# Clustered attention and two dense blocks: similarities three heads ahead, second weights and first sums earlier

**Trace summary.** The page is one execution under the profiler, slowest core; times in us unless marked ns, Lnnn a source line. Parts: engine busy times, 40 slices in busy tenths (PEclk is TensorE's granted clock), DMA queues, the critical chain, the costliest instruction groups (busy, mean ns, idle before and its releaser), DMA issues.

```text
span 758.2 us, 13145 instructions
## 1 busy us (share of the span) xinstructions
PE 746.8 (98%) x4374; PEld 680.5 (90%) x4374; DVE 521.6 (69%) x778; ACT 522.7 (69%) x1049; POOL 543.9 (72%) x488
## 2 busy tenths in 40 slices
PE   8999999999999799999999999999999999999997
PEld 7899999999889699999999999998898988989896
DVE  6889889989996657685457866565666654455442
ACT  5788888788787777877787787764555546445433
POOL 6446658879838969787768979766987676765730
PEclk9999999999999899999999999999999999999999
DMA  7577677678661411121211312122121224212102
GB/s 204 132 177 177 160 185 187 142 187 201 153 167 36 124 61 56 58 90 63 70 57 56 98 56 70 56 78 77 55 70 57 81 73 142 68 56 85 42 29 84
DMA packets 43475, 76.19 MB, mean 100 GB/s; under 512 B 8560, under 2 KB 14928, under 8 KB 43408
## 3 DMA queue, kind: packets, MB, share of 16 engines
q1 hardware_dynamic: 43264, 75.05, 36.3%
q10 hardware_dynamic: 144, 0.30, 0.1%
HBM read 47.64 MB, written 4.67 MB: 69 GB/s over the span
## 4 chain that ended last, share of the span: by engine, by line
PE 66%; POOL 1%; DMA 1%; DVE 1%; ACT 0%; issue 0%; SPq 0%; ACTq 0%
PE s_ps L1334 10%; PE s_ps L1335 10%; PE s_ps L1336 10%; PE pt_ps L1390 3%; PE pt_ps L1391 3%; PE pt_ps L1389 3%; PE s_ps L1391 2%; PE pt_ps L1357 2%; PE s_ps L1357 2%; PE s_ps L1356 2%; PE s_ps L1390 2%; PE pt_ps L1356 2%; PE s_ps L1389 2%; PE pt_ps L1358 2%; PE s_ps L1358 2%; PE pt_ps L1367 1%
## 5 line engine op out<-in xcount | busy, mean ns | idle before, releaser
L645 POOL TENSOR_TENSOR a_lo<-w_in_raw,a_hi 128x512 fp32r<-128x512 f32 x96 | 124.2, 1306 | 58.3 <-ACT a_hi L902 58.0
L1334 PE MATMUL s_ps<-b_hi,a_hi 128*128 128x384 f32 x448 | 152.5, 340 | 3.8 <-DVE u L1137 1.8
L1335 PE MATMUL s_ps<-b_lo,a_hi 128*128 128x384 f32 x448 | 152.4, 340 | 0.0
L1336 PE MATMUL s_ps<-b_hi,a_lo 128*128 128x384 f32 x448 | 151.8, 339 | 0.0
L651 POOL TENSOR_TENSOR w_out_lo<-w_out_raw,w_out_hi 128x512 fp32r<-128x512 f32 x64 | 87.6, 1368 | 56.5 <-ACT w_out_hi L909 56.4
L1151 DVE TENSOR_TENSOR hid_lo<-hid,hid_hi 128x384 fp32r<-128x384 f32 x128 | 115.3, 920 | 2.9 <-ACT hid_hi L890 2.2
L1053 DVE TENSOR_TENSOR p_lo<-pt_ps,p_hi 128x512 fp32r<-128x512 f32 x144 | 98.4, 686 | 20.7 <-ACT p_hi L798 17.5
L798 ACT ACTIVATE p_hi<-pt_ps 128x512 fp32r<-128x512 f32 x144 | 85.9, 596 | 30.2 <-PE pt_ps L1283 30.2
L1334 PEld LDWEIGHTS s_ps<-b_hi,a_hi 128*128 128x128 f32 x448 | 85.0, 190 | 9.5 <-issue 5.0
L1047 DVE TENSOR_REDUCE neg_max<-s_ps 128x1 f32<-128x768 f32 x96 | 91.2, 950 | 2.6 <-PE s_ps L1271 1.0
L789 ACT ACTIVATE probs<-s_ps,neg_max 128x768 f32<-128x768 f32 x96 | 86.2, 898 | 5.2 <-DVE neg_max L1047 4.0
(11 more groups left out here) (191 smaller groups left out, 1829.8 us busy)
## 6 DMA issues: line engine op xcount, KB each, us to landing
w_in_raw<-in_w_in SPq DMA_DIRECT2D x64, 256.0 KB, 3.3
w_out_raw<-in_w_out SPq DMA_DIRECT2D x64, 256.0 KB, 2.6
qk_raw<-in_qk SPq DMA_DIRECT2D x16, 384.0 KB, 3.6
v_raw<-in_v SPq DMA_DIRECT2D x16, 192.0 KB, 3.9
kb<-qk_lo SPq DMA_DIRECT2D x16, 192.0 KB, 3.0
inv_all<-inv_dram SPq DMA_DIRECT2D x16, 192.0 KB, 3.7
o_low<-o_sb SPq DMA_DIRECT2D x16, 192.0 KB, 3.2
out_y<-y_out SPq DMA_DIRECT2D x12, 256.0 KB, 2.7
```

Of the source, the lines that this page charges most:

```text
L645: pool.tensor_tensor(lo[:, 2 * part:2 * part + 2], raw[:, part % 2], hi[:, 2 * part:2 * part + 2].bitcast(f32), ALU.subtract).then_inc(a_r ...
L1334: pe.matmul(dst, a_h[:, a, d], b_h[:, b, d], start=opens and d == 0, stop=False, skip_group_check=True)
L1335: pe.matmul(dst, a_h[:, a, d], b_l[:, b, d], start=False, stop=False, skip_group_check=True)
L1336: last = pe.matmul(dst, a_l[:, a, d], b_h[:, b, d], start=False, stop=d == 1, skip_group_check=True)
```

**Starting point.**

| what | before |
|---|---|
| device time of the profiled execution / its span | 759.92 / 758.2 us |
| PE busy, share of the span | 746.8 us, 98% |
| DVE / ACT / POOL busy | 521.6 / 522.7 / 543.9 us |
| 60 to 90 us (attention): PE, DVE, ACT, POOL busy of 30 us | 29.95, 27.14, 24.14, 17.38 us |
| 250 to 260 us (start of the blocks): PE busy of 10 us, granted clock | 6.40 us, 0.71 |
| 310 to 410 us (blocks): PE busy of 100 us, granted clock | 100.00 us, 1.00 |
| waits of PE for DVE `p_lo` / for ACT `probs` in the attention, sums | 0.9 / 0.6 us |

**Reference program.**

```python
# 16 heads (B*H) of 768 rows and 64 features, 16 centroids
q_assign = argmax(q_n @ c_n.T); k_assign = argmax(k_n @ c_n.T)     # normed q, k, centroids
mask   = q_assign[:, None] == k_assign[None, :]
scores = where(mask, scale * q @ k.T, -1e9)
attn   = exp(scores - max(scores)); attn = attn / (sum(attn) + 1e-9)
x = (attn @ v)                     # all heads, as 1536 x 512
h = x @ w_in1;  g = softplus(h);                x = g @ w_out1     # w_in 512 x 2048, w_out 2048 x 512
h = x @ w_in2;  g = h * clip(h + 3, 0, 6) / 6;  y = g @ w_out2
```

**Modification.**

- The similarities of a head are made three heads ahead as a whole: thirds 0 and 1 at the third tile (`j == 2`), third 2 at the fifth; before, third 0 was made three heads ahead at the fifth tile and the others a head later, at tiles 0 and 2. GpSimd scales q and k of the head four ahead, not three, and does so last in a head's turn.
- DVE takes the maxima (`sim_best`) near the end of one head and makes the one-hot mask (`sim_tops_all`) near the beginning of the next.
- The epsilon is added to the row sums on ACT instead of DVE.
- The second pair of weight tiles is loaded at once in the last head but one, ahead of that head's outputs; GpSimd alone splits it and the first `w_out` parts inside the last two heads.
- In the first step DVE makes the sum `c21` ahead of `hid_low`.
- In a step the second products come in pairs of units between pairs of block products: 2,0,2,0,2,2 instead of 2,1,1,1,2,1.

```diff
 # SyncE, head n
+                if n == NH - 2:
+                    sp.wait_ge(sims, 2 * NH)
...
+                    load_w_in(1, 0)
+                    load_w_in(1, 1)
                 if n:
                     inverses_in(n - 1)
                     move_output(n - 1)
...
-                if n >= NH - 2:
...
-                    load_w_in(1, n - NH + 2)
                 if n + 2 < NH:
                     place_q(sp, n + 2)
                     place_k(sp, n + 2)
 # GpSimd, head n
+            def first_weights(k):
+                if k == 1:
+                    pool.wait_ge(parts_moved[0], parts_done(NH - 2))
+                    pool.wait_ge(parts_moved[1], parts_done(NH - 1))
+                a_first_sums(k)
+                first_high(k, 0)
+                a_low(k, 0)
+                a_last_sums(k)
                 for part in (1, 2, 3):
+                    first_high(k, part)
+                    a_low(k, part)
...
                     qk_low(n + 2)
-                if n + 3 < NH:
-                    qk_scale(n + 3)
+                if n == 0:
+                    qk_scale(3)
                 if n + 1 < NH:
                     v_split(n + 1)
                 if 6 <= n < 14:
                     b0_head(n)
-                if n == NH - 2:
-                    first_weights()
-            first_w_out(0)
-            first_w_out(1)
-
-            for k in range(LAST_STEP):
+                if n + 4 < NH:
+                    qk_scale(n + 4)
+                if n >= NH - 2:
+                    first_weights(n - NH + 2)
+                    first_w_out(n - NH + 2)
+
+            for k in range(1, LAST_STEP):
...
 # ScalarE
+                    if q == 2:
+                        act.wait_ge(exp_ready, NT * (n + 1))
+                        act.activation(row_sum[:, n % 2], row_sum[:, n % 2], ACT.Copy, bias=EPS_SUM).then_inc(sum_step, 1)
...
-                if k + 1 < LAST_STEP:
+                if 0 < k < LAST_STEP - 1:
                     a_high(k + 1, 0)
 # VectorE
+            def sim_best(n):
+
+                dve.wait_ge(sims, 2 * n + 2)
+                dve.wait_ge(scores, 5 if n == 2 else NT * (n - 3) + 7)
+                dve.tensor_reduce(sim_max[:, :], all_sims.rearrange("p (j c) -> p j c", c=CLUSTERS), X, ALU.max).then_inc(sim_step, 2)
...
-                dve.tensor_scalar(row_sum[:, n % 2], row_sum[:, n % 2], EPS_SUM, None, ALU.add).then_inc(sum_step, 1)
...
+                        if n and q == 0 and n + 2 < NH:
                             sim_tops_all(n + 2)
+                        if q == 2 and n + 3 < NH:
+                            sim_best(n + 3)
                         row_max(g + 2)
...
-                hid_low(k, 0)
+                if k:
+                    hid_low(k, 0)
                 c12_sum(k)
+                if k == 0:
+                    c21_sum(k)
+                    hid_low(k, 0)
 # TensorE
-                        for _ in range((0, 2, 1, 1, 1, 2, 1)[i] if k > 1 else (0, 0, 0, 2, 2, 2, 2)[i]):
+                        for _ in range((0, 2, 0, 2, 0, 2, 2)[i] if k > 1 else (0, 0, 0, 2, 2, 2, 2)[i]):
                             second_wide(k - 1, u)
...
-                        for _ in range((0, 3, 2, 1, 2, 3, 1)[i]):
+                        for _ in range((0, 3, 0, 3, 0, 3, 3)[i]):
                             second_out(k - 1, u)
...
-                        elif n + 2 < NH and j in (0, 2):
-                            score(g + 2, extra=lambda: similarities_third(n + 2, 1 + j // 2))
+                        elif n + 3 < NH and j == 2:
+                            score(g + 2, extra=lambda: (similarities_third(n + 3, 0), similarities_third(n + 3, 1)))
                         elif n + 3 < NH and j == 4:
-                            score(g + 2, extra=lambda: similarities_third(n + 3, 0))
+                            score(g + 2, extra=lambda: similarities_third(n + 3, 2))
```

More of the change, by code:

```diff
@@ L454, in _ @@
                     place_onehots(n + 1)
+                if n == NH - 2:
+                    sp.wait_ge(sims, 2 * NH)
+                    sp.wait_ge(qk_lo_ready[0], NH // 2)
+                    sp.wait_ge(qk_lo_ready[1], NH // 2)
+                    load_w_in(1, 0)
+                    load_w_in(1, 1)
                 if n:
@@ L461, in _ @@
                     load_w_out(n - NH + 4)
-                if n >= NH - 2:
-                    sp.wait_ge(sims, 2 * NH)
-                    sp.wait_ge(qk_lo_ready[0], NH // 2)
-                    sp.wait_ge(qk_lo_ready[1], NH // 2)
-                    load_w_in(1, n - NH + 2)
                 if n + 2 < NH:
@@ L651, in w_out_low, with first_high @@
                 pool.tensor_tensor(w_out_lo[q % 3][:, :], w_out_raw[:, q % 2], w_out_hi[q % 3][:, :].bitcast(f32), ALU.subtract).then_inc(w_out_ready, 1)
-            def a0_high(part):
+            def first_high(k, part):
                 if part == 3:
-                    pool.tensor_copy(a_hi[0][:, 6], s3_buf[:, :, :]).then_inc(a_hi_ready, 1)
+                    pool.tensor_copy(a_hi[k][:, 6], s3_buf[:, :, :]).then_inc(a_hi_ready, 1)
                 else:
[L659 to L666, removed]
+                    pool.wait_ge(a_sum, 4 * k + 2 * part)
+                    pool.tensor_copy(a_hi[k][:, 2 * part:2 * part + 2], w_in_raw[k][:, part % 2]).then_inc(a_hi_ready, 1)
+            def first_weights(k):
[6 more added lines that the diff above has]
+                a_last_sums(k)
                 for part in (1, 2, 3):
-                    a0_high(part)
-                    a_low(0, part)
+                    first_high(k, part)
+                    a_low(k, part)
             def first_w_out(q):
@@ L738, in _ @@
                     a_last_sums(k + 1)
-                if k:
-                    w_out_low(2 * k)
+                w_out_low(2 * k)
                 if k + 1 < LAST_STEP:
@@ L743, in _ @@
                         a_low(k + 1, part)
-                if k == 0:
+                if k == 1:
                     x_sum(PAIRS - 1)
@@ L894, in a_high @@
                 act.wait_ge(w_in[k % 2], 32 * (k // 2 + 1))
-                if part == 0 and k >= 2:
+                if part == 0:
                     act.wait_ge(products, N_PRODUCTS * (k - 1))
+                    if k == 2:
+                        act.wait_ge(a_ready, 2 * A_PARTS)
                 if part == 3:
@@ L906, in w_out_high @@
                 act.wait_ge(w_out[q % 2], 16 * (q // 2 + 1))
+                if q == 2:
+                    act.wait_ge(w_out_ready, 2)
                 if q >= 3:
@@ L913, in b_high @@
                 if e == 1:
-                    act.wait_ge(x_f_ready, PAIRS)
+                    act.wait_ge(x_f_ready, PAIRS - (B_NEEDS[i] == 0 and B_PLACE[i][0] == 0))
                     act.wait_ge(pv, 2 * NH)
@@ L1022, in sim_tops @@
                                   ALU.is_equal).then_inc(tops_ready, 1)
+            all_sims = s_ps[0][:, S:S + 2 * SIMS]
+            def sim_best(n):
+                dve.wait_ge(sims, 2 * n + 2)
+                dve.wait_ge(scores, 5 if n == 2 else NT * (n - 3) + 7)
+                dve.tensor_reduce(sim_max[:, :], all_sims.rearrange("p (j c) -> p j c", c=CLUSTERS), X, ALU.max).then_inc(sim_step, 2)
             def sim_tops_all(n):
[L1026 to L1029, removed]
                 dve.wait_ge(sim_step, 2 * n + 2)
                 dve.wait_ge(tops_tr, n)
+                if n > 2:
+                    dve.wait_ge(scores, NT * (n - 2) + 3)
                 dve.tensor_tensor(tops[:, :, :, :].rearrange("p r j c -> p j r c"),
-                                  s.rearrange("p (j r c) -> p j r c", r=2, c=CLUSTERS),
+                                  all_sims.rearrange("p (j r c) -> p j r c", r=2, c=CLUSTERS),
                                   sim_max[:, :].rearrange("p (j r) -> p j r", r=2).unsqueeze(3).to_broadcast([P, NT, 2, CLUSTERS]),
@@ L1056, in inverses @@
             def inverses(n):
-                dve.wait_ge(exp_ready, NT * (n + 1))
-                dve.tensor_scalar(row_sum[:, n % 2], row_sum[:, n % 2], EPS_SUM, None, ALU.add).then_inc(sum_step, 1)
                 dve.wait_ge(sum_step, n + 1)
@@ L1096, in _ @@
                     if g + 2 < TILES:
-                        if q == 1 and n + 2 < NH:
+                        if n == 0 and q == 1:
+                            sim_best(2)
+                            sim_tops_all(2)
+                        if n and q == 0 and n + 2 < NH:
                             sim_tops_all(n + 2)
+                        if q == 2 and n + 3 < NH:
+                            sim_best(n + 3)
                         row_max(g + 2)
@@ L1182, in _ @@
                 c22_sum(k)
-                hid_low(k, 0)
+                if k:
+                    hid_low(k, 0)
                 c12_sum(k)
+                if k == 0:
+                    c21_sum(k)
+                    hid_low(k, 0)
                 hid_value(k, 1)
                 hid_value(k, 2)
-                c21_sum(k)
+                if k:
```

(11 more changed lines are left out.)

**Estimate beforehand.** The prediction took TensorE to bound both stages touched. From 760.5 us it added 14 us for waits in the attention and took off 2.5 us at the start of the blocks: 772 us, range 760 to 783.

**Outcome.** Change in run time: +3.8%.

The kernel after took 789.8 us (785.69 to 791.44), the kernel before 760.44 us: over all runs a ratio of 1.0379, with a 95% interval of 1.0332 to 1.0426. The execution profiled after took 791.44 us and has a span of 789.6 us, 31.4 us more than before.

A forecast was written before the change was run, and what follows sets the result against it.

The forecast's parts named there:

- The loop: Attention, each head: placing, load, scaling, similarities and last score close a loop of 15.3 us against a period of 14.4 us.
- the sum: Whole kernel: 760.5 us before, plus 14 us for the attention's waits, less 2.5 us at the blocks' start, gives 772 us.
- 10 to 24 us for the waits: Attention: TensorE's waits for the similarities' data over about 12 heads cost 10 to 24 us, likeliest 14 us.
- Its own terms: Attention: at least 0.9 us of waiting in each of about 12 heads, plus about 1 us per head on average.
- 1 us a head on average: Odd heads: GpSimd scales, sums outputs, then makes the parts to place, adding 1 us or so per head on average.
- the other side: Attention: loads land early, the loop hides behind TensorE's work, waits of 3.5 us and slowed clock go; 755 us; faster 0.14.
- the forecast of 2.5 us won: Start of the blocks: early second weights remove a 1.7 us wait, the earlier sum much of 1.8 us; 2.5 us won.
- this return: Start of the blocks: ACT has three softplus tiles ahead of the third product's copy, so part of the waiting returns.
- Pairs of block products: Blocks: the products already run back to back, so their pairing was counted as nothing.
- Mask and epsilon: Attention: moving them has little to win, as TensorE waited only 0.9 us for DVE and 0.6 us for ACT.

**Why the prediction was wrong in its size.**

**The main cause.** The forecast was 772 us, within 760 to 783; the kernel took 789.8 us. The first similarities of newly loaded data were moved from the fifth to the third tile of a head, while the load of their data stayed in SyncE's queue behind the eight transfers that place the next q and k. That made a loop longer than TensorE's work on a head: load, scaling on GpSimd, similarities, last score of the head, placing, next load. A head went from 14.39 to 17.08 us, and the kernel from 760.44 to 789.8 us. TensorE paid for the loop twice, in waits of 20.4 us and in a lowered clock behind them, 13.5 us. With the load merely issued ahead of those eight transfers, and all of the change kept, the kernel took 755.16 us; with the similarities, their scaling and their mask put back, and the rest of the change kept, it took 753.93 us.

**The loop was foreseen, and the direction was right.** The prediction read from the trace before that placing, load and scaling take 11.4 us after a head's last score, added 3.9 us from the similarities to the next last score, and found 15.3 us against a period of 14.4. In the trace after, scaling ends at 155.98 and the similarities that it feeds start at 156.09, after an idle time of 3.07 us.

**The step that failed: the sum charged the waits at their length alone, with nothing for the clock behind them.** It had 10 to 24 us for the waits, likeliest 14; measured were 20.4 us of waiting before the similarities, inside that stretch. Its own terms, 0.9 us and about 1 us in each of 12 heads, come to 22.8 us; the 14 was set below them without a reason. But 22.8 us too would have given only 781 us. What the sum lacked is what TensorE does behind a long wait. From 156.10 to 163.30 us, after the wait of 3.07 us, the granted clock was 0.53, near the lower of its two levels (1.2 of 2.4 GHz); the products into the output followed each other every 0.32 us (158.81, 159.13), against 0.18 us at full clock (165.67, 165.85). Five such stretches, at 0.53 to 0.76, cost 13.5 us. Waits and clock make 33.9 of the 35.3 us that the attention grew.

The Trainium skill, "TensorE: Matmul & The Clock Gate", section "HAM oscillation — how this bites in real kernels", describes a kernel in which a wait for a transfer in every turn of a loop has the next turn start at the low clock. By that rule TensorE pays for the wait and again behind it; the trace agrees in five heads, at 0.53 to 0.76, and shows heads that waited and kept 1.00.

**The lowered clock sits inside the loop, and the odd heads are the longer way round.** Lines of the timeline after, for an odd head (138 to 143 us), the next one (168 us) and the odd head behind it:

```profile
138.35 1.81 POOL L531 TENSOR_TENSOR o_sb<-o_sb,o_low 128x768 f32<-128x768 f32 x1
...
140.23 2.23 POOL L540 TENSOR_TENSOR xf<-o_sb,inv_all 128x768 f32<-128x768 f32 x1
...
142.53 0.49 SPq L417 DMA_DIRECT2D inv_all<-inv_dram  x1
...
168.23 0.52 SPq L381 DMA_DIRECT2D qk_raw<-in_qk  x1
...
173.70 1.05 PE L1251 MATMUL s_ps<-cent_f,qk_raw 128*128 128x32 f32 x8
...
177.25 0.51 PE L1296 MATMUL s_ps<-kb,qb 96*128 96x512 f32 x2
```

From the similarities to the end of the head's last score it took 7.1 us at 0.53 (156.09 to 163.17) and 4.1 us at 1.00 (173.70 to 177.76); the prediction had used 3.9 us throughout, so each slow stretch also put off the next load. From head 4 on (heads count from 0) the long waits (2.29 to 3.11 us) stand in the even heads, the shorter ones (none to 1.88 us) in the odd. The loads that they wait for are issued a head earlier: in an odd head 7.0 us after the last score (142.53 to 149.49), in an even one 5.1 us (163.17 to 168.23). In the odd head GpSimd first sums and scales an output (138.35 to 142.46), and both the copy of the inverses ahead of the placing in SyncE's queue (142.53) and the low parts to be placed (145.14) come after that. The prediction had estimated 1 us a head on average for this; the trace shows 1.9 us in every other head, which is that average, so this term held.

**The clock's price was shown by adding work.** With 30 empty products ahead of the similarities in each of 12 heads the kernel took 783.64 us, 6.2 us less than without them, although they are 20.2 us of added work. The longest wait fell from 3.1 to 1.5 us and the clock from 30 to 240 us rose from 0.93 to 1.00.

**The sign of the clock was in the profile before.** There TensorE waited 1.7 and 1.8 us near each other at the start of the blocks, and the stretch from 250 to 260 us had a granted clock of 0.71. The prediction used this only for what the other side could win, not for what its own forecast waits would bring.

**The start of the blocks: the forecast of 2.5 us won came out at 1.3 us.** From the last turning of the maxima to the first second product it took 51.5 us before (210.07 to 261.54) and 50.1 us after (245.39 to 295.52). The early second weights did remove the wait for them, but TensorE reached the third product of the second step sooner than ACT, behind its three softplus tiles, had made the copy that this product needs: 4.2 us in one piece, where two waits of 1.7 and 1.8 us had been. The prediction named this return. It had no price for what follows: behind that wait the granted clock was 0.55 (291.5 to 297 us), much as behind the two waits before (0.50 from 255 to 261 us).

**Pairs of block products: counted as nothing, and the stretch they are in got 2.6 us shorter.** From the first second product to the end it was 496.7 us before (758.2 - 261.54) and 494.1 us after (789.6 - 295.52). Of this, 0.9 us is one wait of TensorE for DVE's `hid_lo` near the end (at 746.67 us before), which the trace after does not have. The pairs differ there over the 31 steps, but they were not tried alone, so what they bring is not shown.

**Mask and epsilon: little to lose or win, as forecast.** With both in place and the load issued early, the trace lists no wait of TensorE from 24 to 240 us, but TensorE still stood idle for 1.3 us of them, against 1.4 us before. With the similarities and the mask put back and the epsilon on ACT it was 0.2 us.

**What to carry to other kernels.**

When work on loaded data is moved earlier, follow the load back to its place in the issuing queue: what stands ahead of it there, and what that waits for, is part of the loop, and one line of order in the queue was worth 34.6 us here (789.8 to 755.16). The Trainium skill, "DMA: Bandwidth & Descriptors", section "Anatomy of one DMA — SWDGE (gpsimd) path", says that a wait on a semaphore is done by the issuing sequencer before dispatch. The trace agrees: in the head shown, the placing started 0.03 us after the last score had ended (163.17, 163.20), and the load, issued from SyncE behind it, came 5.0 us later (168.23).

When a change is forecast to make TensorE wait in the middle of dense work, look for the clock behind any wait that the trace before already has, and put that in the sum beside the wait itself.

**What was not expected of the hardware.**

The clock behind a wait has no fixed price. After waits of 2.50, 2.68 and 3.07 us the next 7 us ran at 0.53 or 0.54, but after one of 3.11 us at 0.75; after one of 1.88 us at 0.76 and after one of 2.29 us at 1.00.
